# Three hidden tiles ahead instead of two: the order of the products in two MLPs, and the hand-over between them

### What is the reference?

```python
x = attn_out.transpose(0, 2, 1, 3).reshape(1536, 512)
# first MLP
h = x @ w_in1;  g = max(h, 0) + alpha * min(h, 0);  x = g @ w_out1
# second MLP
h = x @ w_in2
P = a0 + a1*h + a2*h**2 + a3*h**3
Q = 1 + |b0|*|h| + |b1|*h**2
out = (P / (Q + 1e-6)) @ w_out2
```

### What was edited?

Three things are changed together.

1. PE runs `first(j)`, `second(j-3)`: a third `first(0,0,2)` is issued before the first MLP's loop, and `tile` takes `j - LEAD`. ACT and DVE keep a lead of two in the first MLP and take three in the second, where `mlp_loop`'s peeled tiles are 0, 1 and 2.
2. `second` of a block's last tile raises a semaphore for each bank but the last (`x_acc_made`, `out_acc_made`), and `end_relu` and `end_ratio` wait bank by bank. They are called inside a tile: `end_relu` at tile 1 of the next block, `end_ratio` in tile 2 between `slope` and the previous tile's `g_hi`. At the seam `end_relu(3)` is in tile 2 too, and `second(1,0,0)` waits for `x2_ready` bank by bank.
3. The second MLP's weight halves go in the order `w_place` gives: w_in of tile s, then w_out of tile s-2. The w_in half is split once `first(0,3,j)` is done, the w_out half once `second(0,3,j)` is. POOL's and SP's loops over it are written out. The wait for all weights is now in `end_ratio`.

```diff
+        LEAD = 3
+        def w_place(m, j, u):
+            if m == 0:
+                return 2 * j + u
+            steps = [(step - 2 * x, x) for step in range(J + 2) for x in range(2)]
+            return 2 * J + [(i, x) for i, x in steps if 0 <= i < J].index((j, u))
...
-            pe.wait_ge(w_ready, 2 * J * m + 2 * j + 1)
+            pe.wait_ge(w_ready, w_place(m, j, 0) + 1)
...
-        def mlp_loop(eng, m, tile, end_block, last_tile=None):
+        def mlp_loop(eng, m, tile, lead, last_tile=None):
             with eng.Fori(0, NB - 1) as b:
-                for j in range(2, J + 2):
-                    tile(m, b + j // J, j % J)
-                end_block(m, b)
-            for j in range(2, J):
+                for j in range(lead, J):
+                    tile(m, b, j)
+                for j in range(lead):
+                    tile(m, b + 1, j, b)
+            for j in range(lead, J):
                 (last_tile or tile)(m, NB - 1, j)
...
-                pe.wait_ge(w_ready, 2 * J * m + 2 * j + 2)
-                if j == 0 and m == 1:
-                    pe.wait_ge(x2_ready, NB * KT + KT)
+                pe.wait_ge(w_ready, w_place(m, j, 1) + 1)
...
+                        if j == J - 1 and kt < KT - 1:
+                            last.then_inc(x_acc_made, 1)
...
                         if j == 0:
+                            pe.wait_ge(x2_ready, NB * KT + t + 1)
                             pe.wait_ge(out_made, b * TH + t + 1)
...
+                        if j == J - 1 and t < TH - 1:
+                            last.then_inc(out_acc_made, 1)
...
+            for j in range(2, LEAD):
+                first(pe, 0, 0, j)
+            mlp_loop(pe, 0, tile, LEAD)
+            for j in range(LEAD):
                 first(pe, 1, 0, j)
-                second(0, NB - 1, J - 2 + j)
+                second(0, NB - 1, J - LEAD + j)
...
+            def tile_relu(m, b, j, ended=None):
+                if ended is not None and j == 1:
+                    end_relu(ended)
...
+                if first_tile:
+                    act.wait_ge(h_taken, n + H_RING)
...
+                if j == 2 and ended is not None:
+                    end_ratio(ended)
+                elif j == 2 and isinstance(n, int) and n == TILES + 2:
+                    end_relu(NB - 1)
+                if not first_tile:
                     act.wait_ge(ratio_made, n2)
-                    hidden_hi(act, n - 1, j + 1)
+                hidden_hi(act, n - 1, j + 1)
...
+            def end_ratio(b):
+                act.wait_ge(w_ready, 4 * J)
                 for t in range(TH):
+                    if t < TH - 1:
+                        act.wait_ge(out_acc_made, b * (TH - 1) + (t + 1))
+                    else:
+                        act.wait_ge(g_used, b * J + (TILES + J))
...
+            def split_w_hi(j, u):
                 c = J_LATE + j
+                act.wait_ge(w2_loaded[c % 2][u], 16 * (c // 2 + 1))
+                if u == 0:
+                    act.wait_ge(h_made, TILES - J + j + 1)
+                else:
                     act.wait_ge(g_used, TILES - J + j + 1)
+                act.activation(slot(j)[0][:, u], stage[:, c % 2 * 2 + u], ACT.Copy).then_inc(w2_hi_made, 1)
             def last_tile_relu(m, b, j):
+                if j < J - 1:
+                    tile_relu(m, b, j)
+                if j == 2:
+                    split_w_hi(0, 0)
+                    split_w_hi(1, 0)
+                split_w_hi(j, 0)
+                if j < J - 1:
+                    split_w_hi(j - 2, 1)
...
-            tile_ratio(1, 0, 0, previous=False)
-            split_w_hi(J - 3)
-            split_w_hi(J - 2)
-            end_relu(0, NB - 1)
-            tile_ratio(1, 0, 1)
-            split_w_hi(J - 1)
-            act.wait_ge(w_ready, 4 * J)
-            mlp_loop(act, 1, tile_ratio, end_ratio)
+            for j in range(3):
+                tile_ratio(1, 0, j)
+                split_w_hi(J - 3 + j, 1)
+            mlp_loop(act, 1, tile_ratio, 3)
...
+                if j == 2 and isinstance(n, int) and n == TILES + 2:
+                    end_relu(NB - 1)
                 hidden_lo(dve, n - 1, j + 1)
```

More of the change, by code:

```diff
@@ L1066, in end_ratio @@
                     act.wait_ge(out_stored, b * 16 * TH + 16 * TH)
                     act.activation(stage[:, t], acc[:, t, 0:DM], ACT.Copy).then_inc(out_made, 1)
-            def split_w_hi(j):
+            def split_w_hi(j, u):
                 c = J_LATE + j
-                for u in range(2):
-                    act.wait_ge(w2_loaded[c % 2][u], 16 * (c // 2 + 1))
+                act.wait_ge(w2_loaded[c % 2][u], 16 * (c // 2 + 1))
+                if u == 0:
+                    act.wait_ge(h_made, TILES - J + j + 1)
+                else:
@@ L1099, in tile_relu, with end_relu @@
                 relu(dve, m, b, j)
                 hidden_lo(dve, number(m, b, j) - 1, j + 1)
-            def end_relu(m, b):
+                if ended is not None and j == 1:
+                    end_relu(ended)
+            def end_relu(b):
                 for kt in range(KT):
@@ L1138, in _ @@
             dve.reciprocal(recip[:], sums[:]).then_inc(recip_made, 1)
[L1139 to L1143, removed]
+            mlp_loop(dve, 0, tile_relu, 2)
+            for j in range(3):
+                tile_ratio(1, 0, j)
+            mlp_loop(dve, 1, tile_ratio, 3)
             hidden_lo(dve, 2 * TILES - 1, J - 1)
@@ L1152, in parts @@
             def parts(j, u):
-                big = (w_hi_b, w_lo_b) if isinstance(j, int) and j >= J_EARLY else (w_hi_a, w_lo_a)
-                at = j - J_EARLY if isinstance(j, int) and j >= J_EARLY else j
-                return [w[:, bass.ds(at, 1), u] for w in big]
+                return [w[:, u:u + 1] for w in slot(j)]
             def last_x():
@@ L1186, in _, with second_mlp, load_w @@
                     lo(c, u, hi_ap, lo_ap)
-            def second_mlp(j, c):
-                for u in range(2):
-                    pool.wait_ge(w2_hi_made, j * 2 + u + 1)
-                    lo(c, u, *parts(j, u))
-            with pool.Fori(0, J_EARLY // 2) as i:
-                for e in range(2):
-                    second_mlp(i * 2 + e, J_LATE + e)
-            for j in range(J_EARLY // 2 * 2, J):
-                second_mlp(j, J_LATE + j)
+            def second_mlp(j, u):
+                pool.wait_ge(w2_hi_made, w_place(1, j, u) + 1 - 2 * J)
+                lo(J_LATE + j, u, *parts(j, u))
+            for step in range(J + 2):
+                if step < J:
+                    second_mlp(step, 0)
+                if step >= 2:
+                    second_mlp(step - 2, 1)
         @block.sync
         def _(sp):
-            def load_w(m, j, slots_before, c):
-                for u in range(2):
-                    if not (isinstance(j, int) and m == 0 and c < 2):
-                        sp.wait_ge(w_ready, slots_before * 2 + u - 3)
-                    src = (w_in_v, w_out_v)[u][m][bass.ds(j, 1)].rearrange("o p n -> p o n")
-                    sp.dma_start(stage[:, c % 2 * 2 + u:c % 2 * 2 + u + 1], src).then_inc(w2_loaded[c % 2][u], 16)
+            def load_w(m, j, u):
+                c = J_LATE * m + j - (0 if m else J_EARLY)
+                if c >= 2:
+                    sp.wait_ge(w_ready, w_place(*((m, j - 2) if m == 0 or j >= 2 else (0, J - 2 + j)), u) + 1)
+                sp.dma_start(stage[:, c % 2 * 2 + u], (w_in_v, w_out_v)[u][m][j]).then_inc(w2_loaded[c % 2][u], 16)
             p = PAIRS - 1
@@ L1212, in _ @@
             sp.wait_ge(b_copied[(N - 1) % 3], 64 * ((N - 1) // 3 + 1))
-            for c in range(2):
-                load_w(0, J_EARLY + c, J_EARLY + c, c)
+            for j in range(J_EARLY, J_EARLY + 2):
+                for u in range(2):
+                    load_w(0, j, u)
             sp.wait_ge(pv_taken, 2 * N)
@@ L1223, in _ @@
                   .then_inc(recip_spread[e], 16)
-            for c in range(2, J_LATE):
-                load_w(0, J_EARLY + c, J_EARLY + c, c)
-            with sp.Fori(0, J // 2) as i:
-                for e in range(2):
-                    load_w(1, i * 2 + e, i * 2 + (e + J), J_LATE + e)
+            for j in range(J_EARLY + 2, J):
+                for u in range(2):
+                    load_w(0, j, u)
+            for step in range(J + 2):
+                if step < J:
+                    load_w(1, step, 0)
+                if step >= 2:
+                    load_w(1, step - 2, 1)
             with sp.Fori(0, B) as b:
```

43 lines of the change are left out of this document (19 added, 24 removed).

### What does the profiler show before the change?

How to read it: one execution, slowest core, us unless ns; L and a number is a source line. 1 busy time by engine, 2 the same in 40 slices (tenths; PEclk the granted TensorE clock), 3 DMA queues, 4 the chain that set the end, 5 groups by cost and what they waited for, 6 DMA issues and landing times.

```text
span 817.5 us, 13189 instructions
## 1 busy us (share of the span) xinstructions
PE 790.8 (97%) x4339; PEld 747.2 (91%) x4339; DVE 557.4 (68%) x948; ACT 492.3 (60%) x836; POOL 295.5 (36%) x330
## 2 busy tenths in 40 slices
PE   6999999999999999999999999979999999999996
PEld 5789999999999999999999999969988988998994
DVE  5777878878864543433444444488888888888885
ACT  2467877777787111211211133479999999999995
POOL 7467988988885895000000046540000000000000
PEclk9999999999999999999999999999999999999999
DMA  7446565474332342000000024400000001001001
GB/s 196 121 111 166 142 174 133 109 197 130 88 82 72 98 120 88 0 0 0 0 0 0 0 79 129 128 27 1 1 14 25 0 0 38 0 0 39 1 1 38
DMA packets 30316, 52.15 MB, mean 64 GB/s; under 512 B 9184, under 2 KB 11328, under 8 KB 30272
## 3 DMA queue, kind: packets, MB, share of 16 engines
q1 hardware_dynamic: 30272, 51.59, 22.9%
HBM read 29.40 MB, written 3.19 MB: 40 GB/s over the span
## 4 chain that ended last, share of the span: by engine, by line
PE 84%; ACT 5%; DVE 5%; issue 3%; DMA 1%; POOL 1%; SPq 1%; POOLq 0%; ACTq 0%; DVEq 0%
PE ps L193 29%; PE ps L1001 16%; PE ps L1009 13%; PE ps L630 4%; PE ps L662 4%; PE ps L673 4%; PE ps L700 4%; PE ps L692 4%; PE ps L693 4%; PE ps L605 2%; ACT scratch L1053 1%; DMA raw<-in_qk 1%; ACT scratch L1059 1%; PE ps L617 1%; ACT scratch L1047 1%
## 5 line engine op out<-in xcount | busy, mean ns | idle before, releaser
L199 ACT ACTIVATE g_hi<-g_f 128x384 fp32r<-128x384 f32 x128 | 67.4, 527 | 218.5 <-PE ps L1001 201.3
L211 DVE TENSOR_SCALAR corr<-ps,alpha_c 128x384 f32<-128x384 f32 x64 | 39.5, 618 | 134.2 <-PE ps L193 134.1
L193 PE MATMUL ps<-x_lo,w_hi_b 128*128 (+1 forms) x352 | 118.8, 337 | 0.0
L193 PE MATMUL ps<-x_hi,w_hi_b 128*128 (+1 forms) x352 | 118.7, 337 | 0.0
L193 PE MATMUL ps<-x_hi,w_lo_b 128*128 (+1 forms) x352 | 118.7, 337 | 0.0
L780 ACT ACTIVATE probs_hi<-ps 128x768 fp32r<-128x768 f32 x96 | 78.1, 813 | 58.8 <-PE ps L673 57.7
L889 DVE TENSOR_REDUCE row_max<-ps 128x1 fp32r<-128x768 f32 x96 | 90.9, 950 | 32.9 <-PE ps L630 32.5
L203 DVE TENSOR_TENSOR g_lo<-g_f,g_hi 128x384 fp32r<-128x384 f32 x128 | 78.3, 611 | 0.6 <-ACT g_hi L199 0.6
L340 DVE TENSOR_TENSOR probs_lo<-ps,probs_hi 128x768 fp32r<-128x768 f32 x64 | 61.0, 953 | 24.1 <-ACT ps L783 24.0
L340 POOL TENSOR_TENSOR probs_lo<-probs,probs_hi 128x768 fp32r<-128x768 f32 x32 | 59.5, 1860 | 38.8 <-ACT probs L783 38.8
L1149 POOL TENSOR_TENSOR w_lo_a<-stage,w_hi_a 128x512 f32 (+1 forms) x10 | 12.7, 1291 | 164.9 <-ACT w_hi_a L1074 164.9
(11 more groups left out here) (132 smaller groups left out, 2091.3 us busy)
## 6 DMA issues: line engine op xcount, KB each, us to landing
stage<-in_moe_w_in SPq DMA_DIRECT2D x27, 256.0 KB, 2.6
stage<-in_moe_w_out SPq DMA_DIRECT2D x27, 256.0 KB, 2.8
raw<-in_qk SPq DMA_DIRECT2D x16, 384.0 KB, 4.2
op_a<-head_hi SPq DMA_DIRECT2D x32, 192.0 KB, 3.4
v_raw<-in_v SPq DMA_DIRECT2D x16, 192.0 KB, 2.4
op_b<-head_hi SPq DMA_DIRECT2D x16, 192.0 KB, 3.4
op_b<-head_lo SPq DMA_DIRECT2D x16, 192.0 KB, 3.6
scratch<-spread SPq DMA_DIRECT2D x16, 192.0 KB, 4.4
```

The costliest lines, as they stand in the source:

```text
L193: last = pe.matmul(h_ps[j % H_RING][:, 0:BLK], a[:, 0, w], x[:, kt, cols], start=(kt == 0 and i == 0), stop=(kt == KT - 1 and i == 2))
L199: act.activation(g_hi[:, j % 2], g_f[:, j % 2], ACT.Copy).then_inc(g_hi_made, 1)
```

### How long did it take before?

| | |
|---|---|
| median of 3 runs | 819.86 us |
| profiled execution: its own time / span | 819.34 / 817.5 us |
| PE busy | 790.8 us (97% of the span), 4339 matmuls |
| DVE / ACT / POOL busy | 557.4 / 492.3 / 295.5 us |
| chain that ended last | PE 84%, ACT 5%, DVE 5%, issue 3%, DMA 1% |
| `stage<-in_moe_w_in`, `stage<-in_moe_w_out` | 27 DMAs each, 256 KB, 2.6 and 2.8 us from issue to landing |
| POOL's subtraction of a weight half (L1149) | 1.29 to 1.39 us mean |

### What was expected?

PE was taken as the bound, busy 790.8 of 817.5 us. Gains 0.47 + 6.95 + 2.9 + 2.1 + 0.96 = 13.4 us took 819.34 to 805.9; with 0.5 for the median, 806.4 us, range 804.8 to 808.0.

### Did it help?

The edit saved 1.6% of the run time.

The changed kernel takes 806.83 us (median of four runs, 805.37 to 808.48) against 819.55 us (818.94 to 820.66, four runs) for the kernel before on the same chip: ratio 0.9844, 95% interval 0.9821 to 0.9867. The forecast was 806.4.

The account below looks back on a forecast made before the run.

Parts of the forecast that it names:

- First MLP's start: First MLP: the third tile of lead removes the late second product S(1) and slow restart, gaining 0.47 us.
- Rival 2: First MLP's start: POOL's weights come 0.3 to 1.3 us late, F(8) waits up to 1 us; 806.9 to 807.4; chance 0.12.
- Between the MLPs: Seam from first to second MLP: the 8.2 us loss shrinks to 1.25 us, a gain of 6.95 us.
- The step that put `x_lo` at 538.7: Seam: DVE ends ratio(1) about 536.9, then two operations and the first `x_lo`; PE waits 1.1 us.
- No 2.30 us before S(1): Seam: PE's 2.30 us idle before the second MLP's S(1) goes, as ACT no longer stops for POOL's last weight half.
- Rival 1: Seam: `x_lo` at 541.5, PE idles 3.9 us, clock falls, about 1.7 us of slow matmuls; 810.8 us; chance 0.12.
- Weight halves: Second MLP's weights in skewed order: cost 0, with ACT standing about 3 us once for a load.
- Block boundaries: Second MLP's three block boundaries: output banks are evicted in time, PE doesn't wait, and all 2.9 us of loss go.
- Tail: End of kernel: PE gains 2.1 us with 1.4 us idle left; one copy instead of three behind PE saves 0.96 us.
- Rival 3: Tail: the last copies save nothing because the outputs' landing is the end; 807.4 us; chance 0.09.
- Steady tiles: Second MLP: S(n-3) releases `g_hi` at +2.3 us, ACT arrives at +2.34; no wait, a close fit.
- rival 4: Second MLP: late release by S(n-3) makes ACT the bound, each further 0.25 us a tile costs 15; 821.4 us; chance 0.03.

### Why was the prediction right?

*First MLP's start.* Right about the 0.47 us. The fit of 0.27 us at F(8) was as close as the rows said: in the profiled execution nothing waits, in the second one of the same kernel PE waited under 0.1 us, and in runs whose edits leave this place alone up to 0.7 us (that with the copies later). Rival 2 is true in some executions, mostly at the low end of its price.

*Between the MLPs.* The step that put `x_lo` at 538.7 was mis-sized. It charged one meeting of the reciprocal steps with POOL and 0.15 us a tile of ACT waiting for DVE; there were two full meetings (1.65 us each), one of which held ACT up 0.92 us. So DVE ended tile 1 at 538.74, where the forecast had 536.9, at a seam that in this execution was 0.4 us later than the forecast's. The first of the four `x_lo` was done at about 540.1, PE started at 540.38, and the loss was 2.5 instead of 1.25 us. (The forecast's own steps add up to 538.4; the 0.3 us up to its 538.7 are about what PE takes to start behind `x_lo` in the trace.) The run without POOL work shows the same from the other side (0.7 us), and the one with the eviction earlier that DVE's order decides when `x_lo` comes: it begins two operations sooner and the wait is 0.9 us shorter. The Trainium skill's rule (SBUF — State Buffer, Who interferes with whom) was the better price for L1171, 1.65 us both times. The den step (L1157) beside POOL took 1.15: it met the last of three subtractions (524.63 to 528.44) near its middle and ended 0.4 us behind it, like the others. A meeting costs what is left of POOL's instruction, in these three rows. No 2.30 us before S(1): right.

*The clock.* "Idle times of 2.30, 1.64 and 1.46 were followed by no slow matmul" was true of that one execution and wrong as a bound. After 2.23 us the clock fell in one execution of the changed kernel and not in the other. Rival 1 wanted 3.9 us of idle for it; with 2.2 to 2.4 us it comes sometimes. Where it comes, it costs about 1.6 us, which is how its executions can lie above the forecast. That it is what spreads the single runs is supported by their mean granted clocks, but not shown, since only two of them were profiled.

*Weight halves.* Cost 0: right; PE waits for none of them in the second MLP, and ACT stood 3.6 us for a load once, as forecast (3). The order itself is worth some 1 to 3 us at the seam, a part of the 6.95; the experiment doesn't fix it better.

*Block boundaries.* All 2.9 us went, as forecast (3.05 by the traces). The lead of two shows what would have happened otherwise.

*Tail.* Wait 1.25 us against 1.4; the gain on PE is the 2.1 us of the forecast. The copies saved 1.3 us, not 0.96: two copies are 0.96, and the rest is presumably that signalling and DMA issues before them run beside PE too. Rival 3 is false: with one signal the 1.3 us come back.

*Steady tiles.* Right in result (rival 4 didn't come), wrong in reason. ACT's release by S(n-3) was not what ended its waits (16.8 of 17.5 us are for DVE); what holds ACT behind the seam is the round over ACT and DVE. Its slack is 0.12 us a tile, less than the 0.20 that the forecast read as ACT's. This is why a seam at which only PE gets through earlier hands a part of its gain back (0.2 to 1.2 us).

*The sum.* The MLPs and the end gave 12.85 us where 13.38 were forecast: 1.25 us too little at the seam, 0.3 more than forecast behind PE's end, 0.15 more at the boundaries, 0.2 in the rest of the first MLP, which the change leaves alone. That the median came within 0.4 us of the forecast is partly luck: in its second measurement the same kernel had 807.91, 1.5 us above it, on a chip where the kernel before had 820.28. One figure doesn't follow from the forecast's own terms: with the wait between the MLPs at nothing they give 805.15, not 804.6.

### What carries over to other kernels?

A product's lead over its consumer has to cover the element-wise chain also where that chain is longest, at a seam or an eviction; work put into that chain early is only free once the lead is there. Before shortening a wait, look at who is behind it: if two other engines run in a round that is barely shorter than the bound's tile, and come through the seam no sooner than before, they lag, and hand the wait back at the next place where the bound needs them. Make the chain itself shorter (here, keep POOL out of its way), or shorten the round, by taking out of it each step that doesn't need the other engine. And before calling a gain lost, cut the timeline at fixed places: here a wait elsewhere, which varies by itself, took as much.

### What did the runs show of the hardware?

- TensorE's clock, by the length of PE's idle time before it restarted: behind 1.2 to 1.6 us no slow matmul. Behind 2.2 to 2.3 us the granted clock fell in two profiled executions (the changed kernel again, one signal for all banks: 2.23 each) and stayed up in two (the changed kernel, 2.23; the kernel before, 2.30); for the two executions of the changed kernel it was 0.68 against 1.00 over the next 5 us. It fell behind all of 2.39, 2.70 (twice), 2.79, 3.43, 3.79 and 5.81 us.
- The slow matmuls do not always come at once, and the length of the idle time doesn't tell when: PE ran four matmuls at full speed first after 2.23 us (five in another kernel) and after 3.79, two after 2.70, none after 2.39, 3.43 and 5.81; slow ones last 0.63 instead of 0.40 us.
- A small ACT instruction (128x1) lasts 0.19 us but the next starts 0.09 us after it: a duration is not what an instruction adds to its queue.
- DVE's L1171, both inputs in SBUF, took 1.65 us beside a POOL subtraction and 0.55 without. `x_lo`, one of whose inputs is in PSUM, took 1.94 us for four beside POOL in the kernel before (535.54, in POOL's 531.89 to 537.97) and the same 1.94 in the changed kernel, where POOL was idle until 541.53.
